# Weight and y sums on GpSimd in pieces, ScalarE's y parts later, six places for out

## The diff under test

GpSimd's weight sums and low parts are cut into pieces. In the gate units, and for the y sums, each piece first waits until VectorE has made a certain product or low part; pairs of block sums become one instruction, for which the weight blocks and operands are put in another order. In the first phase its y work stands earlier in the step, behind the layer norm of two tiles before. The first part of a unit's weights no longer waits for GpSimd's sums. ScalarE makes the y parts of the next group's operands in another order, most of them later in the pair of units. A load of a y sum waits for the store of that sum alone, not for the last. `out_sb` has six places in place of four; the stores of its first half are issued one unit earlier, those of the second half ahead of the loads of weights. The split of `w_out` into two loads and its parts over the units changes too, and `y_sb` and `w_raw_odd` change their places in memory.

```diff
-        out_stored = [sem(f"out_stored{i}") for i in range(4)]
+        out_stored = [sem(f"out_stored{i}") for i in range(6)]
...
-            out_sb = tensor(ph, "out_sb", [P, 4, GT])
+            out_sb = tensor(ph, "out_sb", [P, 6, GT])
...
-        OP_OF_STEP = (0, 1, 6, 7, 8, 9, 2, 3, 10, 11, 12, 4, 5, 13, 14)
+        OP_OF_STEP = (1, 2, 6, 7, 8, 9, 0, 3, 10, 11, 13, 4, 5, 12, 14)
         FRESH = (0, 1, 4, 5, 10, 11, 12)
-        A20, A22, A01, A11, A02, A10, A00, A12, A21 = range(M3 * KD)
+        A01, A20, A22, A11, A02, A10, A00, A12, A21 = range(M3 * KD)
         RESULTS = ((2, 0), (2, 1), (0, 0), (1, 1), (1, 0), (0, 1))
         RAW_Y = {2: (0, 0), 3: (2, 1), 8: (1, 0), 9: (1, 1)}
         SUM_OF_STEP = {14: 0, 4: 1, 6: 2, 13: 3, 5: 4, 7: 5, 0: 6, 1: 7, 10: 8, 11: 9, 12: 10}
-        SUMS_IN_UNIT = {2: (0, 3), 3: (3, 5), 4: (5, 7), 5: (7, 9), 6: (9, 11)}
-        WO_IN_UNIT = {1: (0, 3), 2: (3, 5), 3: (5, 7), 4: (7, 9), 5: (9, 11), 6: (11, 12)}
+        SUMS_IN_UNIT = ({2: (0, 1), 3: (1, 4), 4: (4, 5), 5: (5, 8), 6: (8, 9), 7: (9, 11)},
+                        {2: (0, 2), 3: (2, 5), 4: (5, 7), 5: (7, 9), 6: (9, 11)})
+        WO_IN_UNIT = {1: (0, 5), 2: (5, 6), 3: (6, 8), 4: (8, 9), 5: (9, 11), 6: (11, 12)}
+        WO_FIRST = 7
         RESULT_READ = (6, 7, 10, 11, 12, 13)
...
-                if U == UNITS:
-                    for b in range(2):
-                        sp.wait_ge(w_stored[b], 16 * 3 * UNITS // 2)
+                if U < UNITS + 2:
+                    sp.wait_ge(w_stored[U % 2], 16 * 3 * UNITS // 2)
...
-            def store_sums(s, u):
-                for i in range(*SUMS_IN_UNIT.get(u, (0, 0))):
+            def store_sums(s, first, last):
+                for i in range(first, last):
                     sp.wait_ge(y_sum_made, SUMS * (s - 1) + i + 1)
                     sp.dma_start(y_sums[s - 1, i, :, :], y_stage[:, i % 2, :]).then_inc(y_sum_stored[i % 2], 16)
 
             def load_y_ops(s):
-                for i in range(2):
-                    sp.wait_ge(y_sum_stored[i], 16 * ((SUMS + 1 - i) // 2) * s)
                 for p in range(PRODUCTS):
+                    if p == 9 and s == 1:
+                        store_sums(s, *SUMS_IN_UNIT[0][UNITS - 1])
                     sp.wait_ge(product_done, PRODUCTS * (UNITS * s - 1) + p + 1)
-                    source = y_block(s, *RAW_Y[p]) if p in RAW_Y else y_sums[s - 1, SUM_OF_STEP[p], :, :]
+                    if p in RAW_Y:
+                        source = y_block(s, *RAW_Y[p])
+                    else:
+                        i = SUM_OF_STEP[p]
+                        sp.wait_ge(y_sum_stored[i % 2], 16 * ((SUMS + 1 - i % 2) // 2 * (s - 1) + i // 2 + 1))
+                        source = y_sums[s - 1, i, :, :]
                     sp.dma_start(y_lo_slot(p), source).then_inc(y_op_loaded[p], 16)
...
+                if U > UNITS and place == 2:
+                    store_out(s - 2, 1)
                 if UNITS <= U + 1 < ALL_UNITS:
                     load_w(U + 1)
                 if s < SUPERS:
                     if place == 1 and s > 1:
                         load_y_raw(s)
-                    store_sums(s, place)
-                    if place == UNITS - 1:
+                    if place < UNITS - 1:
+                        store_sums(s, *SUMS_IN_UNIT[s - 1].get(place, (0, 0)))
+                    else:
                         load_y_ops(s)
-                if U > UNITS and place == 2:
-                    for n in range(2):
-                        store_out(s - 2, n)
+                if U > UNITS and place == 1:
+                    store_out(s - 2, 0)
...
+                if part == 0:
+                    add(w_lo_slot(U, 6, 2), raw[:, A02:A10 + 1, :], raw[:, A00:A12 + 1, :], ALU.subtract)
+                    add(w_lo_slot(U, 8, 2), raw[:, A20:A22 + 1, :], raw[:, A01:A11 + 1:3, :], ALU.subtract)                        .then_inc(w_first_added, 1)
+                    pool.wait_ge(w_first_added, 2 * U + 1)
+                    add(w_lo_slot(U, 6), w_lo_slot(U, 6), raw[:, A20:A20 + 1, :])
+                    add(w_lo_slot(U, 7), w_lo_slot(U, 7), raw[:, A22:A22 + 1, :], ALU.subtract).then_inc(w_added, 1)
+                elif part == 1:
+                    add(w_lo_slot(U, 10, 2), twice(A21), raw[:, A22:A11 + 1, :])
+                    add(w_lo_slot(U, 12, 2), twice(A02), raw[:, A11:A10 + 1:2, :])
+                    add(w_lo_slot(U, 14), raw[:, A01:A01 + 1, :], raw[:, A00:A00 + 1, :], ALU.subtract)                        .then_inc(w_first_added, 1)
+                else:
+                    pool.wait_ge(w_first_added, 2 * U + 2)
+                    add(w_lo_slot(U, 10, 2), w_lo_slot(U, 10, 2), raw[:, A01:A20 + 1, :], ALU.subtract)
+                    add(w_lo_slot(U, 12), w_lo_slot(U, 12), raw[:, A12:A12 + 1, :])
+                    add(w_lo_slot(U, 14), w_lo_slot(U, 14), raw[:, A10:A10 + 1, :], ALU.subtract).then_inc(w_added, 1)
+
+            def w_lo_part(U, q):
+                ops = PARTS[q]
+                pool.wait_ge(w_hi_made, 3 * U + q + 1)
+                whole = w_raw[U % 2][:, ops, :] if q == 0 else w_plain[:, U % 2, ops, 1, :]
+                add(w_ops[:, U % 2, ops, 1, :], whole, w_ops[:, U % 2, ops, 0, :].bitcast(fp32),
+                    ALU.subtract).then_inc(w_lo_made, 1)
 
...
+                if FIRST_Y <= m < TILES:
+                    pool.wait_ge(ln_ready, 2 * (m - 2))
+                    if m < FIRST_Y + 4:
+                        sum_first_y(m - FIRST_Y)
+                    else:
+                        for p_y in range(3 * (m - FIRST_Y - 4), 3 * (m - FIRST_Y - 3)):
+                            y_lo_part(p_y)
                 if live(m, 0):
...
                     nc.gpsimd.tensor_tensor(rstd[:, :], var_eps[:, :], minus_half[:, :],
                                             ALU.pow).then_inc(rstd_ready, 1)
-                if FIRST_Y <= m < FIRST_Y + 4:
-                    sum_first_y(m - FIRST_Y)
-                if FIRST_Y + 4 <= m < TILES:
-                    for p in range(3 * (m - FIRST_Y - 4), 3 * (m - FIRST_Y - 3)):
-                        y_lo_part(p)
...
             run_steps(step)
             make_bonus(TILES, TILES % 2)
+            weights_free(0)
+            w_lo_part(0, 0)
+            add_weights(0, 0)
+            add_weights(0, 1)
             run_steps(step, TILES)
-            add_weights(0)
-            w_lo_parts(0)
+            pool.wait_ge(ln_ready, 2 * TILES - 2)
+            add_weights(0, 2)
+            w_lo_part(0, 1)
+            w_lo_part(0, 2)
             run_steps(step, TILES + 1)
-            for U in range(ALL_UNITS):
+            pool.wait_ge(ln_ready, 2 * TILES)
+            weights_free(1)
+            w_lo_part(1, 0)
+            add_weights(1, 0)
+            w_lo_part(1, 1)
+            add_weights(1, 1)
+            add_weights(1, 2)
+            w_lo_part(1, 2)
+
+            def gate_unit(v):
+                U = 2 * v
                 s, u = U // UNITS + 1, U % UNITS
-                if U + 1 < UNITS:
-                    add_weights(U + 1)
-                    w_lo_parts(U + 1)
-                if U < UNITS:
+                q = 6 * (v - 1)
+                if made_here(U + 1):
+                    weights_free(U + 1)
+                    pool.wait_ge(prod_ready, q + 3)
+                    w_lo_part(U + 1, 0)
+                    pool.wait_ge(prod_ready, q + 4)
+                    add_weights(U + 1, 0)
+                    pool.wait_ge(prod_lo_ready, q + 5)
+                    w_lo_part(U + 1, 1)
+                    pool.wait_ge(prod_lo_ready, q + 6)
+                    add_weights(U + 1, 1)
+                    add_weights(U + 1, 2)
+                    w_lo_part(U + 1, 2)
+                if s == 1:
                     for f in range(*WO_IN_UNIT.get(u, (0, 0))):
                         wo_lo_part(f)
                 if s < SUPERS:
-                    for i in range(*SUMS_IN_UNIT.get(u, (0, 0))):
+                    for i in range(*SUMS_IN_UNIT[s - 1].get(u, (0, 0))):
+                        pool.wait_ge(prod_lo_ready, q + 6)
+                        sum_y(s, i)
+
+            def value_unit(v):
+                U = 2 * v + 1
+                s, u = U // UNITS + 1, U % UNITS
+                q = 6 * v
+                if made_here(U + 1):
+                    weights_free(U + 1)
+                    w_lo_part(U + 1, 0)
+                    add_weights(U + 1, 0)
+                    w_lo_part(U + 1, 1)
+                    add_weights(U + 1, 1)
+                    add_weights(U + 1, 2)
+                    if U > 1:
+                        pool.wait_ge(prod_ready, q + 1)
+                    w_lo_part(U + 1, 2)
+                if s == 1:
+                    for f in range(*WO_IN_UNIT.get(u, (0, 0))):
+                        wo_lo_part(f)
+                if s < SUPERS:
+                    for k, i in enumerate(range(*SUMS_IN_UNIT[s - 1].get(u, (0, 0)))):
+                        if made_here(U + 1):
```

(143 more changed lines are left out.)

## The program it belongs to

```
# 1: linear attention with decay, 4 batches, 8 heads, 768 steps, head size 48
for t in range(S):
    cur = einsum('bhd,bhe->bhde', u[None] * kt, vt)
    y[:, :, t] = einsum('bhd,bhde->bhe', rt, state + cur)
    state = wt[:, :, :, None] * state + einsum('bhd,bhe->bhde', kt, vt)
# 2: x = y as 3072 tokens x 384
h = x @ w_in                      # 384 -> 1024
solu = h * softmax(h)
x = layer_norm(solu) * g_ln @ w_out   # 1024 -> 384
# 3: the part that the change is about
gate = sigmoid(x @ w_gate)        # 384 -> 1536
val = x @ w_val                   # 384 -> 1536
out = (gate * val) @ w_out        # 1536 -> 384
```

## Baseline

| what | value |
|---|---|
| time, median of 3 runs (lowest to highest) | 840.51 us (839.93 to 840.55) |
| the profiled execution's own time | 839.06 us |
| its span | 837.3 us |
| TensorE matmul busy | 761.9 us (91%) |
| VectorE busy | 611.2 us (73%) |
| ScalarE busy | 316.8 us (38%) |
| GpSimd busy | 372.6 us (44%) |
| mean granted TensorE clock | 0.966 |

### Profiler output for the unedited kernel

How to read it: one execution, slowest core, us unless ns; L and a number is a source line. 1 busy time by engine, 2 the same in 40 slices (tenths; PEclk the granted TensorE clock), 3 DMA queues, 4 the chain that set the end, 5 groups by cost and what they waited for, 6 DMA issues and landing times. The chain is left out here.

```text
span 837.3 us, 15462 instructions
## 1 busy us (share of the span) xinstructions
PE 761.9 (91%) x6082; PEld 627.3 (75%) x6082; DVE 611.2 (73%) x914; ACT 316.8 (38%) x590; POOL 372.6 (44%) x394
## 2 busy tenths in 40 slices
PE   8998999999999999899788795968999989699997
PEld 7787888888888777796667574756777868587786
DVE  6888888888888886548676855656668676566764
ACT  2374343434344535454333324413232443224232
POOL 5685343445676765686969635420112360000000
PEclk9999999999999999999989996997999999899999
DMA  9624242455333420457444357352543633424302
GB/s 271 218 73 136 93 142 88 152 171 163 100 129 96 135 77 25 156 198 265 160 148 147 120 202 294 112 188 87 183 159 127 244 134 100 164 99 154 124 2 75
DMA packets 39736, 119.51 MB, mean 143 GB/s; under 512 B 4336, under 2 KB 10096, under 8 KB 39664
## 3 DMA queue, kind: packets, MB, share of 16 engines
q1 hardware_dynamic: 39664, 118.53, 41.3%
HBM read 87.58 MB, written 30.93 MB: 142 GB/s over the span
## 5 line engine op out<-in xcount | busy, mean ns | idle before, releaser
L1327 PE MATMUL product_ps<-y_ops,w_ops 128*128 128x512 f32 x360 | 151.1, 420 | 56.3 <-DVE snaps L1164 19.9
L1328 PE MATMUL product_ps<-y_ops,w_ops 128*128 128x512 f32 x360 | 144.9, 403 | 0.0
L1329 PE MATMUL product_ps<-y_ops,w_ops 128*128 128x512 f32 x360 | 144.3, 401 | 0.0
L1327 PEld LDWEIGHTS product_ps<-y_ops,w_ops 128*128 128x128 f32 x360 | 70.0, 195 | 89.4 <-DVE snaps L1164 32.9
L1164 DVE TENSOR_TENSOR snaps<-snaps,product_ps 128x512 f32<-128x512 f32 x96 | 63.6, 684 | 53.0 <-PE product_ps L1329 52.9
L528 POOL TENSOR_TENSOR y_ops<-y_ops_plain,y_ops 128x512 fp32r<-128x512 f32 x45 | 63.1, 1435 | 63.5 <-ACT y_ops L794 63.2
L1329 PEld LDWEIGHTS product_ps<-y_ops,w_ops 128*128 128x128 f32 x360 | 70.3, 195 | 15.6
L1328 PEld LDWEIGHTS product_ps<-y_ops,w_ops 128*128 128x128 f32 x360 | 70.4, 196 | 11.1
L1164 DVE TENSOR_TENSOR snaps<-product_ps,snaps 128x512 f32<-128x512 f32 x72 | 49.4, 688 | 29.4 <-PE product_ps L1329 28.8
L1327 PE MATMUL mlp_ps<-lnt_hi,w_mid_hi 128*128 128x384 f32 x184 | 66.3, 360 | 0.0
L650 POOL TENSOR_TENSOR rk_sb<-rk_sb,g_sb 112x512 f32<-112x512 f32 x23 | 28.0, 1216 | 85.4 <-DVE q_sb L1034 84.6
(11 more groups left out here) (130 smaller groups left out, 1791.7 us busy)
## 6 DMA issues: line engine op xcount, KB each, us to landing
vrk_sb<-in_vrk SPq DMA_DIRECT2D x24, 672.0 KB, 6.2
w_ops<-w_scratch SPq DMA_DIRECT2D x16, 768.0 KB, 4.5
rk_sb<-in_rk SPq DMA_DIRECT2D x24, 448.0 KB, 5.1
w_ops<-w_scratch SPq DMA_DIRECT2D x16, 640.0 KB, 6.8
w_ops<-w_scratch SPq DMA_DIRECT2D x16, 512.0 KB, 5.4
w_scratch<-w_ops SPq DMA_DIRECT2D x8, 768.0 KB, 3.6
y_sum_scratch<-y_stage SPq DMA_DIRECT2D x22, 256.0 KB, 2.0
y_ops_plain<-y_sum_scratch SPq DMA_DIRECT2D x22, 256.0 KB, 5.9
```

What stands on the lines that cost most here:

```text
L1327: nc.tensor.matmul(out_ap, hi, w_hi, start=first, stop=False, skip_group_check=skip_group_check)
L1328: nc.tensor.matmul(out_ap, hi, w_lo, start=False, stop=False, skip_group_check=skip_group_check)
L1329: return nc.tensor.matmul(out_ap, lo, w_hi, start=False, stop=last, skip_group_check=skip_group_check)
```

## On the chip

The kernel now needs 1.3% more time.

The changed kernel takes 849.98 us (median of 4 runs, 848.73 to 851.66); the kernel before took 840.22 us in the runs beside it (836.96 to 840.55). The ratio is 1.0126, 95% interval 1.0095 to 1.0157: slower by about 10 us, 1.3%, which is small but outside the noise, where 22 us less were forecast.

What follows compares the result with a forecast made beforehand. The prediction took TensorE to bound the second phase, with standstills that the change shortens. Its terms, 15 + 8 + 3 + 1 - 5 = 22 us, taken from 840.5 us gave 818.5 us, range 806 to 832 us.

Steps and rivals of the forecast that it cites:

- the charge for the first phase: First phase: y work ahead of the attention's operands can delay tiles; charged with late weights at 5 us together.
- The stores of out, 15 us: Second phase: with six places and earlier first-half stores, copies of out and TensorE behind them stop waiting; gain 15 us.
- The first change of y operands, 8 us and 3 us for the clock: Second phase: loads wait for their own y sum alone, saving 8 of TensorE's 10.17 us; without the standstill's low clock, 3 more.
- Fewer and finer pieces on GpSimd, 1 us: At 395 to 420 us: fewer instructions help busy GpSimd, and TensorE's 6.2 us wait for VectorE may shrink; gain 1 us.
- Weights made late by the waits for products: Second phase: GpSimd pieces waiting for VectorE's products make weights later; charged with first-phase delays at 5 us together.
- the charge of 5 us: Both phases: one cost of 5 us for weights made later and first-phase tiles delayed by y work.
- the prediction's own case for a slower kernel: Weights late in six units, 5 us each, first phase loses 5: 35 against 27 us gained, about 848 us; slower 0.07.

## Looking back

### Why the prediction was wrong

The change made the kernel 10 us slower (849.98 against 840.22 us) because of one block in the first phase, tiles 19 to 23, which costs 47.5 us in the trace, while all the rest of it together gains: GpSimd's low parts of y, moved ahead of the attention's multiplies, wait there about 14 us a tile for ScalarE's high parts. With that block alone put back the changed kernel took 800.43 us; with that block alone put into the kernel before, that took 888.29 us.

The prediction summed 27 us of gains in the second phase and 5 us of costs. The direction failed at one step, the charge for the first phase. The gains were sized too small besides: with the block put back 38.8 us were gained, so that even this kernel, at 800.43 us, lies outside the forecast of 806 to 832 us.

**The charge for the first phase.** The prediction said that y work ahead of the attention's operands "can delay tiles of the first phase" and put it with other costs at 5 us. That charge came from no row of the trace, and it did not ask what the moved work itself waits for. The work alone is small: 4.15 us of low parts a tile, where GpSimd waited 2.73 us for VectorE anyway. GpSimd's low parts need ScalarE's high parts, which ScalarE makes last in the tile before; behind the low parts stand the multiplies that the next tile's scores need. GpSimd waited 70.1 us in five places, 14 us each, and the step went from 14.3 to 23.7 us. The run with ScalarE's high parts at the start of its step took 801.84 us with GpSimd's order untouched, which shows that the wait and not the work was the price. The new wait for the layer norm, the other candidate, is not the cause: without it the changed kernel took 854.01 us, in one run. The diff alone held the answer: it moved one engine's half of a pair of producer and consumer, and left the other half at the end of its step. The page and the trace of before could not show it as a wait, since there it was 0.34 us a tile.

**TensorE's clock** was down in these tiles, which the prediction did not count. From 260 to 280 us the granted clock was 0.74, against 1.00 in the same stretch of the kernel before. So TensorE ran at 1.2 GHz in place of 2.4 for part of the time, in tiles in which it also stood still for up to 5.6 us for the multiplies. The stretch, after:

```profile
260.00:280.00 20.00, 13.47 (x166) 10.97 (x164) 8.48 (x12) 5.04 (x10) 9.27 (x9) 0.74 0.10 35
```

The Trainium skill, page "TensorE: Matmul & The Clock Gate", section "HAM oscillation — how this bites in real kernels", describes a kernel whose repeated waits drop the clock again at each turn. By that the trace agrees: right behind its wait in each of these tiles TensorE's score matmuls took 417 ns (269 ns before), and those about 11 us later 218 ns, as before. The clock is down in every stretch of 20 us from 260 to 360 us (0.74, 0.74, 0.82, 0.84, 0.83), and it is at 1.00 from 240 to 340 us in the run where the high parts come first. Slow matmuls lie on the way round the ring: in the tile that starts at 264.56 us the first eight intervals between the matmuls into h_ps, the first MLP's product, add up to 3.56 us, where eight of the later ones would be 1.84 us (0.23 us each), and VectorE's next step waits for the last of them. By that the clock has 1.7 us of the tile's 9.4 us more, an estimate from these matmuls alone.

**The stores of out, 15 us: the mechanism was right, the size too small.** The prediction held that the copies of out wait for a place whose store has not ended, and that TensorE waits behind them. The six places and earlier stores alone, put into the kernel before, gave 23.3 us (815.91 us), and no wait for a store is left. Counted had been TensorE's waits behind the copies, 16.1 us. But the units in which the copy stood shrank by 13.3 and 8.6 us, 5.8 us more than these waits. The trace before has TensorE's first matmul after the 9.85 us standstill at 0.79 us, where they take 0.39 us ahead of it, so a part of it is the lower clock behind the wait; how the rest splits was not measured.

**The first change of y operands, 8 us and 3 us for the clock: mostly missed.** The prediction held that a load of a y sum comes early once it waits for its own sum alone. TensorE still waits there for 7.29 us (10.17 before), ScalarE for its first load of a y sum 13.69 us (14.13 before), and the clock in the 10 us around it is 0.66. From the start of unit 7 to that of unit 9 it took 49.8 us and takes 48.6 us: 1.2 us in place of 11. The wait for one's own sum did not bring the loads in time: ScalarE's first high part of y starts 17.4 us after the unit's start before and 17.0 us after. In the changed kernel the first of these loads is issued at 535.96 us, 8.5 us into unit 7, behind the stores of one unit's weights and the loads of another's (1,920 KB each, issued from 530.42 and 532.62 us), and from 533 to 545 us the profile has the DMA engines busy throughout (shares of 0.97 to 1.04). That points to the traffic ahead of the loads, but no run took it away, and ScalarE's new order was not timed alone either.

**Fewer and finer pieces on GpSimd, 1 us: too small.** From the start of unit 1 to that of unit 7 the kernel took 127.0 us before and takes 117.4 us after, 9.5 us less, and TensorE's waits for VectorE's reads between 395 us and the end fell from 17.7 to 7.5 us. Two waits of TensorE made most of it, 6.16 and 5.47 us. Each stood behind one multiply by gates on VectorE, of 7.60 and 6.92 us, where the median of these multiplies is 0.68 us; during both, GpSimd worked without a gap. Units 3 and 5, which held them, are 14.6 us shorter after (25.4 and 23.4 to 17.1 us each), while units 4 and 6 are 4.5 us longer. With only the six places and earlier stores, and GpSimd as before, such a multiply still took 7.60 us, and TensorE's longest wait for one of VectorE's sums from PSUM was 6.1 us. In the changed kernel with the first phase's block put back and GpSimd's waits for products taken out, the longest multiply took 1.82 us and the longest such wait was 1.2 us. So it does not take the waits to be rid of the long multiplies. GpSimd's pieces and their order are what is left that bears on it; they were not tried alone. Of the second phase's 34.7 us, this, units 7 and 8, and the two copies of out are 9.5 + 1.2 + 21.9 = 32.6 us.

**Weights made late by the waits for products: absent.** They were part of the charge of 5 us, and most of the prediction's own case for a slower kernel, about 848 us. That this case came close to 849.98 us is luck: TensorE has no wait for GpSimd's weights in the second phase of the changed kernel. With the first phase's block put back, the kernel was no faster without GpSimd's waits for products: 803.97 us against 800.43 with them.

### What to carry to other kernels

When work moves up in one engine's list, follow its operands to the engine that makes them and ask where in that engine's list they stand, and what stands behind the moved work: a wait of 0.34 us at the end of a step became one of 14 us near its start. Where producer and consumer sit on two engines, move both or neither. A change of many parts should be timed by part: here one block of seven lines turned 39 us of gain into 10 us of loss, and the start times of the same instruction in both traces, unit by unit, showed where. And a mean can hide one bad instruction: look at the longest of a group too, and at what the engines beside it did during it.

### What else the runs showed of the hardware

The three low parts of y took GpSimd 3.71 us in the changed kernel, where VectorE stood still beside it, 4.15 us before, and 4.72 us where they ran in the kernel with the high parts first. The multiplies by gates on VectorE have both inputs in SBUF. Their mean was 1,482 ns before (products kept at the back, 340 to 656 us) and 825 ns with the change's pieces, but the median is 684 and 685 ns. Two of the eighteen, of 7.60 and 6.92 us, make the difference. Lines of the kernel before:

```profile
L1214 DVE TENSOR_TENSOR prods_back_plain<-gates,prods_back_plain 128x512 f32<-128x512 f32 x18 | 26.7, 1482 | 0.0
```

```profile
410.82 7.60 DVE L1214 TENSOR_TENSOR prods_back_plain<-gates,prods_back_plain 128x512 f32<-128x512 f32 x1
416.61 1.27 POOL L528 TENSOR_TENSOR y_stage<-y_raw 128x512 f32<-128x512 f32 x1
...
419.68 0.80 PE L1327 MATMUL product_ps<-y_ops,w_ops 128*128 128x512 f32 x1 [6.16 <-DVE snaps L1164]
...
455.28 6.92 DVE L1214 TENSOR_TENSOR prods_back_plain<-gates,prods_back_plain 128x512 f32<-128x512 f32 x1
```

GpSimd ran its instructions without a gap up to 417.88 us, and in the second case up to 461.65 us. The two multiplies ended at 418.42 and 462.20 us, each about 0.5 us after that (GpSimd's spans are rough). So one VectorE instruction was held up through several GpSimd instructions in a row, not only through one. The change did not make these multiplies shorter in general: those of the products kept at the front had a mean of 833 ns before and have 1,007 ns after (387 to 700 us).

The Trainium skill, page "GPSIMD Engine Reference", section "1. Specifications", has GpSimd's SBUF interfaces shared with VectorE, with contention for instructions with two SBUF inputs. The traces agree as far as they go: VectorE's sums with one operand in PSUM took 684 ns on the mean before and 683 ns after.
